# Moving small table steps, one weight piece and the token transposes in an expert loop

**Profile.** The page is one execution under the profiler, slowest core; times in us unless marked ns, Lnnn a source line. Parts: engine busy times, 40 slices in busy tenths (PEclk is TensorE's granted clock), DMA queues, the critical chain, the costliest instruction groups (busy, mean ns, idle before and its releaser), DMA issues.

```text
span 854.8 us, 17518 instructions
## 1 busy us (share of the span) xinstructions
PE 787.2 (92%) x6242; PEld 739.0 (86%) x6242; DVE 604.6 (71%) x1245; ACT 359.5 (42%) x783; POOL 311.0 (36%) x329
## 2 busy tenths in 40 slices
PE   5999995159999999999999999999999999999997
PEld 3888874158989999999999999999899989999997
DVE  6999997787697658766876787678667775873211
ACT  5888883032435234423442344234423432343332
POOL 6666661012554124412540263035303521342233
PEclk9999998569999999999999999999999999999999
DMA  7677751043223002200220122012201310131000
GB/s 299 214 248 248 249 205 38 0 152 99 74 68 108 28 0 78 96 28 4 90 99 9 48 77 77 0 49 77 77 0 49 101 52 0 49 101 53 1 1 28
DMA packets 22408, 70.03 MB, mean 82 GB/s; under 512 B 2912, under 2 KB 9312, under 8 KB 22368
## 3 DMA queue, kind: packets, MB, share of 16 engines
q1 hardware_dynamic: 19296, 60.06, 20.3%
q0 software_dynamic: 3072, 9.44, 3.2%
HBM read 60.05 MB, written 9.44 MB: 81 GB/s over the span
## 4 chain that ended last, share of the span: by engine, by line
issue 42%; POOL 18%; PE 12%; DVE 8%; ACT 1%; POOLq 1%; DMA 0%; DVEq 0%; ACTq 0%
POOL act_lo L738 13%; PE ps L1093 12%; POOL out L752 2%; POOL rows L703 2%; DVE at_q L851 1%; DVE at_q L940 1%; DVE w_lo L959 1%; DVE gate L1011 1%; DMA raw<-in_w 0%; ACT gate L801 0%; PE ps L1053 0%; POOLq L737 0%; DVE cuts L848 0%; DVE room L899 0%; DVE slot_add L912 0%
## 5 line engine op out<-in xcount | busy, mean ns | idle before, releaser
L738 POOL TENSOR_TENSOR act_lo<-gate,act_hi 128x384 fp32r<-128x384 f32 x128 | 148.2, 1158 | 368.6 <-ACT act_hi L805 368.4
L805 ACT ACTIVATE act_hi<-gate 128x384 fp32r<-128x384 f32 x128 | 67.2, 525 | 184.9 <-DVE gate L1011 180.7
L1093 PE MATMUL ps<-w_out_hi,act_hi 128*128 128x384 f32 x384 | 131.7, 343 | 9.7 <-POOL act_lo L738 9.7
L1093 PE MATMUL ps<-yT_hi,w_in_hi 128*128 128x384 f32 x384 | 133.8, 349 | 2.1 <-DVE gate L1011 0.9
L1011 DVE SCALAR_TENSOR_TENSOR gate<-gate,ps 128x384 f32<-128x384 f32 x128 | 70.5, 551 | 86.5 <-ACT gate L801 83.8
L1093 PE MATMUL ps<-yT_hi,w_in_lo 128*128 128x384 f32 x384 | 130.1, 339 | 0.0
L1093 PE MATMUL ps<-yT_lo,w_in_hi 128*128 128x384 f32 x384 | 129.6, 338 | 0.0
L1093 PE MATMUL ps<-w_out_hi,act_lo 128*128 128x384 f32 x384 | 129.0, 336 | 0.0
L1093 PE MATMUL ps<-w_out_lo,act_hi 128*128 128x384 f32 x384 | 128.7, 335 | 0.0
L801 ACT ACTIVATE gate<-ps,three 128x384 f32<-128x384 f32 x128 | 73.2, 572 | 64.9 <-PE ps L1093 64.3
L789 ACT ACTIVATE act_hi<-ps 128x384 fp32r<-128x384 f32 x64 | 31.4, 492 | 146.6 <-PE ps L1093 146.6
(11 more groups left out here) (182 smaller groups left out, 1577.7 us busy)
## 6 DMA issues: line engine op xcount, KB each, us to landing
raw<-in_w SPq DMA_DIRECT2D x48, 512.0 KB, 3.3
attn_wrk<-in_wrk SPq DMA_DIRECT2D x24, 768.0 KB, 4.7
attn_v<-in_v SPq DMA_DIRECT2D x24, 192.0 KB, 4.9
x_rows<-attn_x SPq DMA_DIRECT2D x24, 192.0 KB, 1.9
raw<-in_w_in SPq DMA_DIRECT2D x6, 512.0 KB, 5.8
raw<-in_w_out SPq DMA_DIRECT2D x6, 512.0 KB, 3.8
rows<-x_rows,gather_ids POOLq DMA_INDIRECT x24
out<-rows,scatter_ids POOLq DMA_INDIRECT x24
```

The costliest lines, as they stand in the source:

```text
L738: pool.tensor_tensor(act[1][:, (H1 + g) % 3, :], gate[:, g % 2, :], act[0][:, (H1 + g) % 3, :].bitcast(F32), ALU.subtract).then_inc(g_lo, 1)
L805: act_.activation(act[0][:, (H1 + g) % 3, :], gate[:, g % 2, :], ACT.Copy).then_inc(act_hi, 1)
L1093: last = pe.matmul(out_, w, d, start=start and n == 0, stop=stop and n == len(passes) - 1)
```

**Starting point.**

| | before |
|---|---|
| median of 3 runs | 855.86 us (854.3 to 856.17) |
| profiled execution, its time | 856.58 us |
| profiled execution, its span | 854.8 us |
| TensorE (PE) busy | 787.2 us, 92% |
| VectorE (DVE) busy | 604.6 us, 71% |
| ScalarE (ACT) busy | 359.5 us, 42% |
| GpSimd (POOL) busy | 311.0 us, 36% |
| granted TensorE clock | 0.973 over the span, 0.9 or more of full speed in each slice of the expert loop |

**Computes.**

```python
def _moe_ref(x, w_gate, w1, w2):            # x 3072 x 384, 8 experts, F 1024
    ...
    flat = (x @ w_gate).flatten()
    for idx in np.argsort(-flat):           # highest logit first
        tok, e = idx // E, idx % E
        if assigned[tok] >= 0 or counts[e] >= cap:
            continue
        assigned[tok] = e
        counts[e] += 1
    for e in range(E):
        mask = assigned == e
        out[mask] = np.maximum(x[mask] @ w1[e], 0.0) @ w2[e]

def _moe2_ref(x, w_in, w_out):              # w_in 384 x 2048, w_out 2048 x 384
    h = x @ w_in
    g = h * np.clip(h + 3.0, 0.0, 6.0) / 6.0
    return g @ w_out
```

**Change tried.** The four edits are these. The last table of the search is written in two separate halves, one ahead of gate 0 and one behind it, and TensorE's count of it and VectorE's reading of the count go from step 1 to step 2. The first table of the next expert has its first half behind gate 14 and its second half behind gate 15, where both were behind gate 14. The fourth weight piece (number 3) is split behind the take-over of the new tokens instead of behind gate 14. The nine transposes of the new tokens stand between out rows 14 and 15 instead of ahead of out row 14.

```diff
--- before.py
+++ after.py
@@ -494,8 +494,8 @@
 SLOT_TURNS = (FIRST // 4, FIRST // 4)
 OUT_AT_H, OUT_AT_G = (3, 5, 6), (0, 1, 4)
 
-LOCATE_AT, NAME_AT, GATHER_AT, CHOOSE_AT, XT_AT = 4, 9, 9, 12, 16
-SPLIT_AT = (8, 10, 12, 14)
+LOCATE_AT, NAME_AT, GATHER_AT, CHOOSE_AT, XT_AT = 4, 9, 9, 12, 17
+SPLIT_AT = (8, 10, 12)
 SPLIT_OWN_AT = 2
 
 
@@ -809,6 +809,7 @@
                         split(e, SPLIT_AT.index(g))
                 if more:
                     take_x(e)
+                    split(e, LOADS)
                     split(e, LOADS + 1)
                 for t in range(ET):
                     act_.wait_ge(res_ready, 3 * e + t + 1)
@@ -843,13 +844,18 @@
                                        first[:, :].unsqueeze(2).to_broadcast(TE), ALU.is_equal))
                 link(dve.tensor_tensor(value[:, :], best[:, :], waiting[:, :], ALU.min))
 
+            def compare(half):
+                shape = [128, TILES // 2, J]
+                dve.tensor_tensor(above[:, half, :], value[:, half].unsqueeze(2).to_broadcast(shape),
+                                  cuts[:, :].unsqueeze(1).to_broadcast(shape), ALU.is_ge).then_inc(above_ready, 1)
+
+            def set_cuts(r):
+                link(dve.tensor_scalar(cuts[:, :], one_to_J[:, :], steps[:, r:r + 1], low[:, r:r + 1], ALU.mult, ALU.add))
+
             def cut(e, r):
-
-                link(dve.tensor_scalar(cuts[:, :], one_to_J[:, :], steps[:, r:r + 1], low[:, r:r + 1], ALU.mult, ALU.add))
-                shape = [128, TILES // 2, J]
+                set_cuts(r)
                 for half in halves:
-                    dve.tensor_tensor(above[:, half, :], value[:, half].unsqueeze(2).to_broadcast(shape),
-                                      cuts[:, :].unsqueeze(1).to_broadcast(shape), ALU.is_ge).then_inc(above_ready, 1)
+                    compare(half)
 
             def find_full(e, r):
 
@@ -1005,14 +1011,17 @@
                     dve.tensor_tensor(yT[1][:, k, :], feat[k], yT[0][:, k, :].bitcast(F32), ALU.subtract).then_inc(yT_lo, 1)
                 if more:
                     narrow(e, ROUNDS - 2)
-                    cut(e, ROUNDS - 1)
+                    set_cuts(ROUNDS - 1)
+                    compare(halves[0])
                 for g in range(H2):
                     dve.wait_ge(gate_relu, H2 * e + g + 1)
                     dve.scalar_tensor_tensor(gate[:, g % 2, :], gate[:, g % 2, :], 6.0, mid[g % 2],
                                              ALU.min, ALU.mult).then_inc(gate_ready, 1)
                     if not more:
                         continue
-                    if g == 1:
+                    if g == 0:
+                        compare(halves[1])
+                    if g == 2:
                         find_full(e, ROUNDS - 1)
                     if g == 3:
                         narrow(e, ROUNDS - 1)
@@ -1033,12 +1042,16 @@
                         update(e)
                     if g == CHOOSE_AT:
                         choose(e + 1)
-                    if g == CHOOSE_AT + 2:
-                        cut(e + 1, 0)
+                    if g == H2 - 2:
+                        set_cuts(0)
+                        compare(halves[0])
+                    if g == H2 - 1:
+                        compare(halves[1])
                     if g in SPLIT_AT:
                         split(e, SPLIT_AT.index(g))
                 if more:
                     take_x(e)
+                    split(e, LOADS)
                     split(e, LOADS + 1)
                 assert not more or chain[1] == phase_links
             run_experts(dve, body)
@@ -1155,7 +1168,7 @@
                             last = product(mid[g % 2], [x[:, k, g * 128:(g + 1) * 128] for x in w_in],
                                            [x[:, k, :] for x in yT], k == 0, k == KC - 1)
                         last.then_inc(mid_ready, 1)
-                    if more and g == 1:
+                    if more and g == 2:
                         count(e, ROUNDS - 1)
                     if more and g == 3:
                         find_any(e, ROUNDS - 1)
```

**Predicted.** TensorE was taken to bound the expert loop, with gains only where its queue stands. The terms 10.5 + 1.5 - 2.5 = 9.5 us came off 855.86 us, giving 846.3 us, with a range of 843.5 to 850.5 us.

**Effect.** The changed kernel takes 842.45 us (median of 4 runs, 842.08 to 844.09), the kernel before 855.08 us in the same comparison (853.92 to 856.17). The direction was right and the size too small.

A forecast was written before the change was run, and what follows sets the result against it.

The forecast's parts named there:

- the wait ahead of out row 15: At an expert's end: gate 15 starts some 1.9 us sooner, the whole wait goes, about 1.5 us in seven experts: 10.5 us.
- the search's last count: It waits for its table's second half; a step later the table is long there, saving 0.2 us an expert: 1.5 us.
- the next expert's first ReLU: Behind take-over, two splits and three copies on ScalarE: 0.6 us late, TensorE waits 0.35 us an expert, 2.5 us given back.
- The nine transposes, 0.9 us, fill TensorE while the gate's parts are made: Ahead of out row 15: the moved transposes, about 0.9 us, fill TensorE while gate 15's two parts are made.
- The forecast's way to a slower kernel: Splits and copies delay first ReLU and count over 2 us an expert: about 860 us; chance of over 0.2% slower 0.04.

**Why the forecast had the right direction and too small a size.**

The main cause of the measured outcome is that VectorE makes gate 15 as soon as its input is there. In the trace before, that input was ready at 519.15 us, at the end of ScalarE's step,

```profile
518.59 0.56 ACT L801 ACTIVATE gate<-ps,three 128x384 f32<-128x384 f32 x1
```

and VectorE began the gate at 521.07 us, since half a comparison table and the split of a weight piece stood ahead of it in its queue. The gate's high and low parts follow it, and TensorE, whose own work was done, stood at out row 15: 1.48 us and 0.11 us for a slower first matmul. With only the table's second half put behind the gate and the split behind the take-over of the new tokens, gate 15 starts 0.03 us after its input, an expert's period falls from 82.57 to 80.97 us, and the kernel takes 844.32 instead of 855.77 us (ratio 0.9869, interval 0.9850 to 0.9887). That is 11.2 of the roughly 12.4 us gained. Against TensorE's own work the gate comes 2.50 us sooner: 1.89 us by VectorE's shorter queue, 0.61 us by an earlier input, since ScalarE's part of the split moved along. No run moved VectorE's split without that part; by an estimate from the trace before, VectorE's 1.92 us would have been enough.

That VectorE's queue runs in order is what the trace shows here: a gate with a ready input is started 1.92 us late, behind work that nobody needed yet. The Trainium skill says the same in "Perfetto Trace Analysis", section "Tensor Engine Instruction (MATMUL, LD_WEIGHTS)": the queues of VectorE, ScalarE and GpSimd are strict FIFO. The trace agrees, by the 1.92 us before and the 0.03 us after.

The step that failed is the sizing of the sum, and in one term also the reason for it. The forecast saved 10.5 us at the wait ahead of out row 15 and 1.5 us at the search's last count, and gave 2.5 us back at the next expert's first ReLU, 9.5 us in all. The terms measured 11.2, 2.6 and 1.7 us. The largest miss, in time and in proportion, is the last count's: what stood in the gap behind it was a wait for gate 0 and not for the table. A further 0.8 us of the distance from the forecast time is the kernel before, which took 855.08 us in the comparison where the forecast set out from 855.86 us.

The steps of the forecast, each against what was measured:

- **The wait ahead of out row 15 goes, 1.5 us in each of seven experts, 10.5 us.** Right in mechanism, a little short: 1.60 us by the period with these edits alone, 11.2 us. The slower matmul behind the wait belongs to it.
- **The nine transposes, 0.9 us, fill TensorE while the gate's parts are made, and this is part of how the wait goes.** Wrong, though no term of the sum hung on it. With only the transposes moved the kernel took 855.99 us beside 855.77 us, with the wait at 1.29 us. They ran ahead of out row 14 before, also within the same stretch; a move between two places ahead of the point that waits adds nothing to fill it. In the changed kernel they make slack ahead of row 15, which is not needed: with them put back ahead of row 14 no wait for a gate's low part was listed.
- **The last count waits for the second half of its table; with the halves around gate 0 and the count a step later, 0.2 us an expert, 1.5 us, are saved.** Undersized, and for the wrong reason. These edits alone took the period from 82.57 to 82.20 us, 0.37 us an expert and 2.6 us in all (852.78 beside 855.77 us). The count did not wait: its twelve small matmuls started within 0.29 us (473.22 to 473.51 in the trace before), as they do with the edits. What waited was the first matmul of gate step 2, which fills the buffer that gate 0 reads. VectorE had both halves of the table ahead of gate 0 and began it 0.79 us after its input was there (472.43 us), as at gate 15. The gate ended at 473.77 us, and the matmul started at 473.82 us:

```profile
471.48 1.83 DVE L851 TENSOR_TENSOR at_q<-value,cuts 128x768 bf16<-128x768 f32 x2
471.85 0.58 ACT L801 ACTIVATE gate<-ps,three 128x384 f32<-128x384 f32 x1 [1.48 <-PE ps L1093]
473.22 0.55 DVE L1011 SCALAR_TENSOR_TENSOR gate<-gate,ps 128x384 f32<-128x384 f32 x1
```

  The size was missed because the forecast took 0.46 us, the busy time shown for the count, as what it needs, and compared it with the 0.60 us to the next matmul. But a matmul's busy time overlaps its successor's. Where nothing waits, the next matmul starts 0.32 us after the count, so 0.28 us was a wait; and the first matmul of out row 0 came 0.26 us ahead of the second instead of 0.17 us, another 0.09 us.
- **The next expert's first ReLU is late because ScalarE now has take-over, two splits and three copies in a row; 0.35 us an expert, 2.5 us.** Right in mechanism, oversized: 0.24 us ahead of the first count, 0.25 us by the period, 1.7 us in all. The ReLU came 2.09 us after the expert's first matmul instead of 1.75 us, 0.34 us late where 0.6 us was forecast; the three copies took 1.26 us in a row with their input ready, where the 1.54 us in the trace before, which was used for the sum, had waits for TensorE within it (they start 0.52 us apart there, as far as three matmuls, and 0.37 us apart in the changed kernel). The cause is the transposes' new place: put back, the period falls to 80.60 us and the gap is gone.

So the sum was 11.2 + 2.6 - 1.7 = 12.1 us by the measured terms, where the forecast had 10.5 + 1.5 - 2.5 = 9.5 us. All three terms missed to the same side. The measured 12.4 us has an interval of 10.9 to 13.9 us (the ratio's interval on 855.08 us), so the single terms rest on the periods and not on the medians. The periods of the single edits add up: 1.60 + 0.37 = 1.97 us, which is what the kernel with both and the transposes in their old place shows (82.57 - 80.60).

The forecast's way to a slower kernel, weight splits and copies that hold up the first ReLU by over 2 us an expert, did not come about: 0.24 us was lost.

**What to carry to other kernels.**

Where TensorE waits for a chain that passes through a shared in-order engine, look for the moment the chain's input was ready, and move what stands between it and the chain's step behind that step. The gain ends where the waiting engine no longer waits (here at 1.60 us, though the gate came 2.50 us sooner), so two such moves can be worth less together than the sum of both alone. Work of the waiting engine that already ran ahead of the wait gains nothing by moving closer to it, and what used it may then come late. Take the length of pipelined matmuls from the distance of starts, in a place where nothing waits, and never from their busy time, and look which instruction stands behind a gap: the small matmuls ahead of it need not be what waited.

**What the runs showed of the hardware that was not expected.**

The same half table took very different times on VectorE, and so did GpSimd's subtraction, by which of the two began first. In the kernel before, the first half behind gate 14 began at 517.36 us, 0.45 us ahead of GpSimd's subtraction, and took 0.96 us; the subtraction took 1.38 us, where most take 1.02 us. The second half began at 518.23 us, inside the subtraction with 0.96 us of it left, and took 1.77 us. So it is in each of the seven experts, with 1.77 or 1.78 us for the second half. In the changed kernel the first half at 509.97 us again lengthened the subtraction to 1.37 us; the second half, behind gate 15 at 511.67 us, began 0.13 us ahead of its end and took 0.95 us. In the kernel with the first table alone in halves it was the weight split at that place that began inside the subtraction, with 0.47 us of it left, and took 1.55 us where it is 1.21 us in the kernel before. In all of these the one that began first kept its time, and the later one became longer by about what was left of the first less 0.14 us (0.96 left, 0.82 longer; 0.51 left, 0.36 longer; 0.47 left, 0.33 longer; 0.13 left, nothing). GpSimd's timeline of the kernel before, then VectorE's and GpSimd's of the changed kernel, then GpSimd's and VectorE's of the kernel with only the first table in halves:

```profile
517.81 1.38 POOL L738 TENSOR_TENSOR act_lo<-gate,act_hi 128x384 fp32r<-128x384 f32 x1 [0.67 <-ACT act_hi L805]
```

```profile
509.97 0.96 DVE L849 TENSOR_TENSOR at_q<-value,cuts 128x768 bf16<-128x768 f32 x1
510.43 1.37 POOL L738 TENSOR_TENSOR act_lo<-gate,act_hi 128x384 fp32r<-128x384 f32 x1 [0.66 <-ACT act_hi L805]
```

```profile
431.41 1.38 POOL L738 TENSOR_TENSOR act_lo<-gate,act_hi 128x384 fp32r<-128x384 f32 x1 [0.68 <-ACT act_hi L805]
432.32 1.55 DVE L964 TENSOR_TENSOR w_lo<-raw,w_hi 128x1024 fp32r<-128x1024 f32 x1 [0.40 <-ACT w_hi L74]
```

The order in time and the lengths are shown; that the two engines hold each other up in access to memory is only argued, and no run took GpSimd's subtraction away.

TensorE's granted clock differs early in the first expert from profile to profile. Windows of the kernel before and of the kernel after (columns: busy us and instructions of PE, PEld, DVE, ACT and POOL, granted clock, DMA share, GB/s):

```profile
195.00:198.00 3.00, 3.00 (x11) 2.69 (x10) 0.85 (x4) 0.00 (x0) 0.00 (x0) 0.50 0.36 134
```

```profile
195.00:198.00 3.00, 3.00 (x20) 2.84 (x19) 1.85 (x5) 0.20 (x1) 0.00 (x0) 1.00 0.49 171
```

In the profile before, the clock was granted at 0.50, the 1.2 GHz level, shortly behind a pause of 2.05 us ahead of the first count; in the profile after, whose pause was 0.74 us, it stayed at 1.00, 2.4 GHz. The first count and the second lie 8.38 us apart in the one and 6.79 us in the other, and these 1.6 us are most of what the two profiled spans differ by (13.8 us) beyond the 12.0 us of the periods. A pause alone does not account for it: in the kernel with only the transposes moved the clock fell before the first count, and in three kernels with a pause of 1.56 to 1.58 us ahead of that count it stayed at 1.00. A granted clock of 0.5 stood in other 3 us windows of the same stretch in the kernels with only the transposes moved and with only the first table in halves (there 0.52), and 0.72 with only gate 0's edit; no edit acts on the program up to there. These and the kernel before are the four that split the weight piece in its old place; the four profiles with the piece moved have no such fall. The ratios fit the periods without it, so it is read as scatter between executions, but with one profile of each kernel that isn't shown, and what sets it off is left open.
